# A chunk's state product in 64x32 array tiles, moved ahead of the product of scores and values

**Profile.** The page is one execution under the profiler, slowest core; times in us unless marked ns, Lnnn a source line. Parts: engine busy times, 40 slices in busy tenths (PEclk is TensorE's granted clock), DMA queues, the critical chain, the costliest instruction groups (busy, mean ns, idle before and its releaser), DMA issues.

```text
span 1356.3 us, 32313 instructions
## 1 busy us (share of the span) xinstructions
PE 1339.7 (99%) x12362; PEld 1092.6 (81%) x12362; DVE 725.1 (53%) x1582; ACT 586.0 (43%) x1242; POOL 779.6 (57%) x860
## 2 busy tenths in 40 slices
PE   8899999999999999999999999999999999999999
PEld 6787788888888888888888888888888888888887
DVE  7867765555555555555555555555555443334333
ACT  6543344433454343355433345443335433335543
POOL 8776766566556655656565655656564444444442
PEclk9999999999999999999999999999999999999999
DMA  5343333333333433333433333343232343323330
GB/s 166 114 145 108 116 116 119 111 111 102 109 112 119 129 109 116 103 106 105 151 105 118 99 109 116 108 140 113 91 98 83 101 125 110 104 94 94 100 121 35
DMA packets 76039, 150.27 MB, mean 111 GB/s; under 512 B 8816, under 2 KB 33648, under 8 KB 75888
## 3 DMA queue, kind: packets, MB, share of 16 engines
q1 hardware_dynamic: 75888, 148.21, 34.7%
HBM read 143.41 MB, written 4.77 MB: 109 GB/s over the span
## 4 chain that ended last, share of the span: by engine, by line
PE 89%; ACT 0%; issue 0%; DVE 0%; DVEq 0%; ACTq 0%
PE psum L700 42%; PE psum L681 40%; PE psum L546 2%; PE psum L538 1%; PE psum L592 1%; PE psum L612 1%; PE psum L582 1%; PE psum L627 1%; PE psum L529 1%; DVE psum L891 0%; DVE x_lo L923 0%; ACT gate L1114 0%; DVE result L927 0%; ACT h_hi L1126 0%; ACT x_hi L1140 0%
## 5 line engine op out<-in xcount | busy, mean ns | idle before, releaser
L1261 POOL TENSOR_TENSOR w_lo<-w_raw,w_hi 128x768 fp32r<-128x768 f32 (+1 forms) x292 | 531.2, 1820 | 530.2 <-ACT w_hi L1133 530.2
L1126 ACT ACTIVATE h_hi<-psum 128x512 fp32r<-128x512 f32 (+1 forms) x288 | 171.3, 595 | 588.5 <-DVE psum L885 506.7
L700 PE MATMUL psum<-h_hi,w_hi 128*128 128x512 f32 x855 | 341.4, 399 | 0.2 <-DVE x_lo L923 0.2
L681 PE MATMUL psum<-x_hi,w_hi 128*128 128x512 f32 (+1 forms) x864 | 334.5, 387 | 1.5 <-issue 1.5
L681 PE MATMUL psum<-x_lo,w_hi 128*128 128x512 f32 (+1 forms) x864 | 334.2, 387 | 0.0
L681 PE MATMUL psum<-x_hi,w_lo 128*128 128x512 f32 (+1 forms) x864 | 334.1, 387 | 0.0
L700 PE MATMUL psum<-h_hi,w_lo 128*128 128x512 f32 x855 | 333.6, 390 | 0.0
L700 PE MATMUL psum<-h_lo,w_hi 128*128 128x512 f32 x855 | 333.0, 389 | 0.0
L885 DVE SCALAR_TENSOR_TENSOR psum<-psum,probs 128x512 f32<-128x512 f32 x184 | 128.6, 699 | 314.7 <-PE psum L681 314.4
L1133 ACT ACTIVATE w_hi<-w_raw 128x768 fp32r<-128x768 f32 x288 | 241.4, 838 | 0.1
L903 DVE TENSOR_TENSOR h_lo<-psum,h_hi 128x512 fp32r<-128x512 f32 x280 | 193.1, 690 | 46.5 <-ACT h_hi L1126 46.4
(11 more groups left out here) (92 smaller groups left out, 984.5 us busy)
## 6 DMA issues: line engine op xcount, KB each, us to landing
w_raw<-w SPq DMA_DIRECT2D x288, 384.0 KB, 3.1
alpha_q<-qa SPq DMA_DIRECT2D x48, 256.0 KB, 3.8
k_raw<-kk SPq DMA_DIRECT2D x48, 128.0 KB, 3.5
probs<-prob_scratch SPq DMA_DIRECT2D x24, 256.0 KB, 3.6
v_sb<-v SPq DMA_DIRECT2D x48, 96.0 KB, 2.7
out<-result SPq DMA_DIRECT2D x18, 256.0 KB, 3.9
level_sb<-level SPq DMA_DIRECT2D x1, 128.0 KB, 3.1
ident_sb<-ident SPq DMA_DIRECT2D x1, 64.0 KB, 2.8
```

The lines of the kernel that those rows point to most:

```text
L681: mm = pe.matmul(h_bank[g % 2][:, cols], a, x[:, cols], start=k == 0 and i == 0, stop=k == K3 - 1 and i == 2)
L700: mm = pe.matmul(out_bank[k], a, x, start=first and i == 0, stop=(last or g == PLAIN - 1) and i == 2, skip_group_check=ph == 0)
L1126: act.activation(h_at(h_hi, x_hi, g)[:, cols], h_bank[g % 2][:, cols], ACT.Relu if g < PLAIN else ACT.Copy).then_inc(hh_made, 1)
L1261: op = pool.tensor_tensor(w_lo[:, g % RING, cols], w_raw[:, g % RAW, cols], w_hi[:, g % RING, cols].bitcast(F32), ALU.subtract)
```

**Old kernel.**

- median of three runs: 1357.28 us (1357.13 to 1360.2)
- profiled execution, span: 1356.3 us
- TensorE matmuls busy: 1339.7 us (99%)
- TensorE weight loads busy: 1092.6 us (81%)
- GpSimd / VectorE / ScalarE busy: 779.6 / 725.1 / 586.0 us
- granted TensorE clock: 9 of 10 or more in each of 40 slices
- share of the chain that ended last: 89% TensorE; 82% two feed-forward lines

**Task.**

```python
def _attn_ref(q, k, v, alpha):
    state = np.zeros((B, H, D, D), dtype=np.float32)
    for t in range(S):
        state = alpha[:, :, t, :, None] * state + np.einsum('bhd,bhe->bhde', k[:, :, t], v[:, :, t])
        y[:, :, t] = np.einsum('bhd,bhde->bhe', q[:, :, t], state)

def _moe_ref(x, domain_probs, w1, w2):          # 4 experts, 384 -> 1024 -> 384
    p = domain_probs / (domain_probs.sum(-1, keepdims=True) + 1e-09)
    for e in range(E):
        out += p[:, e:e + 1] * (np.maximum(x @ w1[e], 0.0) @ w2[e])

def _moe2_ref(x, w_in, w_out):                  # 384 -> 2048 -> 384
    h = x @ w_in
    return (h * np.clip(h + 3.0, 0.0, 6.0) / 6.0) @ w_out
```

**Change tried.**

`carry` is done in 64x32 array tiles in place of 64x64 tiles: sixteen matmuls with 32 columns of weights in place of eight with 64, over the same keys and values, into the same columns of the same two banks. It is called ahead of the score and value product in place of between that product and the query product. Since it now writes first, it carries the start flag (its first half), and the score and value product has that flag only where there is no `carry`. No wait is added or taken away.

```diff
                 for jp in range(2):
                     for i in range(2):
-                        for jj in range(2):
-                            lo = 512 * jj + KV_AT + jp * HEAD_D
-                            mm = pe.matmul(scores(n)[own(i), lo:lo + HEAD_D], k_rows[own(jj), jp, own(i)],
-                                           v_sb[n % 2][own(jj), jp, i, :], start=False, stop=True,
-                                           skip_group_check=True)
-                return mm
+                        for hh in range(2):
+                            for jj in range(2):
+                                lo, k = 512 * jj + KV_AT + jp * HEAD_D, 64 * i + 32 * hh
+                                pe.matmul(scores(n)[quarter(i, hh), lo:lo + HEAD_D],
+                                          k_rows[own(jj), jp, k:k + 32], v_sb[n % 2][own(jj), jp, i, :],
+                                          start=jp == 0, stop=True, skip_group_check=True)
...
                     pe.wait_ge(s_made, carried(n))
+                if not last_of_seq(n):
+                    carry(n)
                 for th in range(2):
...
-                                               start=th == 0, stop=not inter, skip_group_check=True)
+                                               start=th == 0 and last_of_seq(n), stop=not inter, skip_group_check=True)
                 if inter:
                     mm.then_inc(pv_made, 1)
-                if not last_of_seq(n):
-                    mm = carry(n)
                 if inter:
                     pe.wait_ge(pv_made, inter_chunks(n))
```

**Predicted.** TensorE, busy 99% of the span, was taken as the bound; 40 visits lengthened by 0.08 us (about 3.2) less 0.7 in four first chunks gave +2.5 us, so 1359.8 us, range 1355.0 to 1362.5.

**Effect.** The kernel now needs 0.62% more time.

| | before | after |
|---|---|---|
| median | 1357.55 us (1357.13 to 1360.20) | 1366.28 us (1364.86 to 1370.33) |
| ratio | | 1.0062, 95% interval 1.0044 to 1.0080 |
| span of the profiled execution | 1356.3 us | 1368.4 us |

A forecast was written before the change was run, and what follows sets the result against it.

The forecast's parts named there:

- the bared wait: Output visit: state product moved from between value and query products uncovers the latter's wait; 0.58 us, 0.18 idle, for 0.34.
- the +2.5 us forecast: Whole kernel: about 3.2 us more over 40 chunks with both products, 0.7 less in four first chunks; 0.18%.
- three first chunks at 0.17 less: Sequences' first chunks, without a query product: each of the four loses about 0.17 us, 0.7 in all.
- the state product's 0.20: Output visit: state product as 32 records next to a burst of the same shape costs 0.20 us for 0.37.
- the other 0.14 us of the 0.34: Score and value product: 0.14 us lies at the change of tile shape; the edit removes two such changes per visit.
- blur it by some tenths: Early visits, partly waiting for other engines: they blur the +2.5 us sum by only some tenths.
- The strongest way to the other side: Self-wait costs no more than a shape change (0.34): visit 0.88 us, total 1350.2 us; faster by over 0.3% had chance 0.08.

**Why the prediction was wrong.**

The kernel became 8.7 us slower (ratio 1.0062), for two reasons that add up: a wait that the move laid bare in the visits among the feed-forward layers, and eight more TensorE matmuls in each of the first eight output visits. With the change in chunks 8 to 47 alone the ratio was 1.0036; with the kernel before, merely given eight more matmuls in each of the first eight output visits, it was 1.0026.

**The main cause is the bared wait, 4.7 us.** The prediction named it: the query product waits for the end of the value product, the state product used to stand between them and fill that time, and once it stands ahead, the wait is bare. That was right. The order alone, with the state product in its old tiles, made an ordinary visit 1.29 us in place of 1.04 and the main stretch (the time from the first feed-forward slot on, 1282.1 us before) 7.5 us longer. The change with that wait left out brought the visit from 1.20 to 1.02 us and the main stretch from 1286.8 to 1281.0 us, a little below the 1282.1 of before. Narrow tiles in the old place, where they cover the wait, took 1281.4. In the main stretch 33 ordinary visits at 0.16 us more come to 5.2 us, of which it shows 4.7.

**The visit's growth was forecast at half its size.** Of the +2.5 us forecast, 2.1 fell to the main stretch (33 visits at 0.08 more, three first chunks at 0.17 less), which grew by 4.7. The prediction had 0.20 for the state product, 0.58 for the value product with the wait and 0.34 for the query product, 1.12 us against 1.04 before; 0.25 + 0.61 + 0.34 = 1.20 was measured. The step that failed here is the state product's 0.20. A product in 64x32 tiles is a burst of sixteen matmuls, each with two records in the trace. The prediction took a burst's cost to be the time in which its 32 records start, put the other 0.14 us of the 0.34 down to the change of tile shape, and struck that out. But that pace belongs to a burst that follows another shape or a wait. A second burst of the same shape right behind the first doesn't keep it. The first 32 records cover 0.40 us, less one record's own 0.20 they start within about 0.20 (6 ns apart); the next 32 cover 0.55 and start within about 0.35 (11 ns apart). The value product therefore begins 0.05 us later than forecast and its records run 0.15 us longer, of which 0.03 come out in the time to the query product, since less is idle behind them (0.06 us for 0.18). The last chunk of a sequence, from which 0.58 was taken, has no burst ahead of its value product and couldn't show this. It also explains the first chunks of the sequences, where 0.17 us was to be saved: 0.71 us before, 0.73 after. Three bursts, 96 records, with no wait at all take 1.02 us, the old mixture of shapes 1.04, so the narrow shape was worth 0.02 us a visit and not 0.17. It isn't the data or the products' own dependences that slow the later bursts: 96 records of zeros in such tiles took 1.04 us too.

As the Trainium skill says (TensorEngine Tiling (Array Packing), Key Properties), changing the tiling mode drains the array. The traces show 0.14 us from the last start of one shape to the first of the next, but not that this is a drain's price: the records of the two shapes overlap by 0.06 us (in a visit before, the next shape starts at 602.21 us and the last record of the first ends at 602.27), with ends that are modelled. A simpler reading fits as well: 32 such records take the array about 0.34 us whatever follows, one burst 0.34, two 0.73, three 1.02, and the 0.14 is the rest of their own work. No run tells the two apart. Either way the changes of shape that this kernel got rid of gave back next to nothing.

**The second cause was put at almost nothing, and is at least as large a miss: 3 to 4 us.** The other step that failed is the first eight chunks: the sum gave them 0.4 us, and the early visits were to "blur it by some tenths". The median left about 4 us for them (8.7 less 4.7), the kernel with dummy matmuls showed 3.6. The first eight chunks are a different stage, where TensorE runs between waits, and there eight more instructions a visit cost more than the visit did. The kernel before with eight dummy matmuls a visit had its first feed-forward slot at 69.6 us in place of 64.2, with the main stretch unchanged at 1282.1. The narrow state product in its old place, with the wait covered, had it at 69.8; the new order without the narrow tiles, and so without more matmuls, at 65.0. So it is the eight more matmuls, whatever they compute, that bring this loss, and not the order or the state product's own length; the bared wait may add what the order alone did, 0.8 us.

How they do it shows in TensorE's stalls that the profile calls issue. They come at fixed counts of its instructions: with only the order changed, the stall of the third output visit still cut in after 26 records, 16 of the state product and 10 of the value product, where before it cut in after 26 of the value product. Eight more matmuls in each visit put other work at that count: in after, the stall with 599 matmul records ahead (598 before) stood inside the fourth chunk's score visit and lasted 1.96 us in place of 1.03, and the kernel with dummy matmuls had the same 1.96 us before the same three records. Ahead of the first slot such stalls add up to 4.7 us before, 7.9 after and 7.2 with the dummies. In the kernels before, after and with the dummies this stall ends 1.42, 1.44 and 1.31 us behind the landing of a DMA packet of 16,384 bytes that the profile marks as instructions, and the one of 1.03 us is that whose packet set out earlier (1.57 us ahead of it, for about 0.7). That makes the supply of instructions the likely reason, inferred from counts and times; no run varied it by itself, and what decides when a packet sets out stays open. Behind the 1.96 us the granted clock fell to its lower level for some microseconds, where it had stayed at 1.00 before, but its share of the loss isn't shown: over the time ahead of the first slot it was at that level for 6.8 us both before and with the dummies. With forty instructions added at the start the stalls moved again, and the median rose by 3.8 us without a clear verdict.

**The strongest way to the other side didn't come.** It was that the wait would cost no more than a change of shape, 0.34 us. It took 0.61 from the value product to the query product.

**What to carry to other kernels.**

Before moving work out from between a producer and a consumer on the same engine, ask what it covers there: here the cover was worth more (0.25 us a visit by the order alone) than what the new place could save. Take the pace of small tiles from a long run of them, not from the first burst behind another shape or a wait. And price an edit's instruction count separately in a stage of short, waiting matmuls: a kernel with the same number of dummy instructions is the control that tells the count from the work.

**What the runs showed of the hardware that was not expected.**

- Short fp32 matmuls in 64x32 tiles start 6 ns apart for the first 32 records and about 11 ns apart behind, so that three bursts of 32 take 1.02 us to the next feed-forward matmul, two 0.73 and one 0.33. A run of 96 such records of zeros took 1.04 us.
- A wait of TensorE for its own matmul made the way from one burst to the next 0.58 us where nothing stood between, against 0.34 to a burst of another shape without a wait. With the wait left out, a visit of two bursts took 0.73 us in place of 0.91, and one of three 1.02 in place of 1.20.
- Stalls without a wait fall at the same counts of TensorE instructions in kernels of the same count, even where the order within is changed; when instructions are added, other work comes to stand at those counts. In after they have 221, 599, 1103 and 1479 matmul records ahead, which are multiples of about 126 apart; the 2.22 us at 1103 is the longest of them. In the window of the one at 599 the DMA engines were nearly idle (0.03), so that busy data transfers don't explain it.
- Each of these four ends 1.4 to 1.5 us after the landing of a DMA packet of 16,384 bytes of the kind instruction. There is one such packet for about 250 of TensorE's records (matmuls and weight loads), which is also what lies between two stalls 126 matmul records apart. Not every stall called issue is of this kind: one of 1.08 us at the start of a visit in after has its last packet 3.6 us behind it.
- After a stall of 1.96 us, with 0.65 us idle shortly before, the granted clock was 0.70 and 0.87 in the next two stretches of 4 us, which is about 3.4 us at the lower of the two levels; after one of 1.03 us in the kernel before, it stayed at 1.00.
